# Where the first expert's second weights are loaded and split: during attention, or at its end and between the row gathers

### What does this kernel compute?

```python
# attention: x (8, 8, 512, 64), state (8, 8, 32, 64)
xread = softmax(x @ state.T / 8) @ state          # per batch and head
sread = softmax(state @ x.T / 8) @ x
x = concat([xread, sread], axis=2)                # 8 * (512 + 32) = 4352 rows of 512
...
# experts: w1 (8, 512, 1024), w2 (8, 1024, 512)
e = argmax(normalised(x) @ normalised(expert_emb).T / tau)      # one expert for each row
out[rows of e] = gate * (relu(x[rows of e] @ w1[e]) @ w2[e])
...
# dense pair: w_in (512, 2048), w_out (2048, 512)
h = out @ w_in
return (h * clip(h + 3, 0, 6) / 6) @ w_out
```

### Which lines change?

Set 0's `w1` chunks stay in attention, one for every fourth row read in place of every second. The raw `w2` chunks 4 and 5 are loaded once the row reads but one are done (`pe_xr` at 15 of 16), and are not split there. Behind the routing four gathers go ahead in place of six; then each further gather is followed by the split of one chunk and the load of the chunk two later, for set 0's chunks 4 to 7 and set 1's 0 to 7 in one row. The state's rows for the routing lie in the operand area, which the routing does not use otherwise, and SyncE no longer waits for set 0.

```diff
-        r_x = raw[:, 1, :].rearrange("p (t c) -> p t c", t=2)
+        r_x = ops[:, 4096:5120].bitcast(F32).rearrange("p (t c) -> p t c", t=2)
...
             sp.wait_ge(x_stored[1], STORES * (B - 1))
-            sp.wait_ge(w_ready, CHUNKS)
             last = P - NS
...
             load_early(0)
-            for n in range(CHUNKS):
-                if n + 1 < CHUNKS:
-                    pool.wait_ge(pe_xr, 2 * n + 1)
+            for n in range(KD):
+                if n + 1 < KD:
+                    pool.wait_ge(pe_xr, 4 * n + 3)
                     wait_count(pool, w_ready, n)
                     load_early(n + 1)
                 split_early(n)
+            pool.wait_ge(pe_xr, 2 * B - 1)
+            for n in range(KD, KD + 2):
+                pool.wait_ge(w_ready, n - 1)
+                load_early(n)
...
-            ahead = 6
+            ahead = 4
             for j in range(ahead):
                 gather_x(j)
-            for n in range(2):
-                load_early(CHUNKS + n)
-            for n in range(CHUNKS):
-                gather_x(ahead + n)
-                split_early(CHUNKS + n)
-                if n + 2 < CHUNKS:
-                    pool.wait_ge(w_ready, CHUNKS + n + 1)
-                    load_early(CHUNKS + n + 2)
-            for j in range(ahead + CHUNKS, SLOT_TILES):
+            for n in range(KD, 2 * CHUNKS):
+                gather_x(ahead + n - KD)
+                split_early(n)
+                if n + 2 < 2 * CHUNKS:
+                    pool.wait_ge(w_ready, n + 1)
+                    load_early(n + 2)
+            for j in range(ahead + 2 * CHUNKS - KD, SLOT_TILES):
                 gather_x(j)
```

### What does the profiler show before the change?

One profiled execution on the slowest core, in us unless ns is written; L12 is line 12 of the kernel. 1 busy time (PEld: TensorE's weight loads), 2 busy tenths in 40 slices (PEclk: granted clock), 3 DMA queues, 4 the chain that ended last, 5 costly groups with the idle time before them and its releaser, 6 DMA issues.

```text
span 1388.1 us, 20493 instructions
## 1 busy us (share of the span) xinstructions
PE 1327.4 (96%) x6719; PEld 1092.4 (79%) x6720; DVE 544.1 (39%) x990; ACT 301.1 (22%) x627; POOL 421.3 (30%) x345
## 2 busy tenths in 40 slices
PE   7883999999999999979999999999999999999998
PEld 4662788888888888857888888888888888888887
DVE  6885221222221222244443344434444344444443
ACT  4763122221221221241111111211111111111111
POOL 3330673665885335767020020100200102001010
PEclk9995999999999999999999999999999999999999
DMA  7991668934554333442010010000100101001000
GB/s 254 331 307 48 219 226 265 226 61 156 165 181 145 104 102 113 148 162 90 1 57 5 1 60 0 32 29 0 60 0 14 47 0 60 0 0 46 1 31 16
DMA packets 60302, 130.58 MB, mean 94 GB/s; under 512 B 11024, under 2 KB 19280, under 8 KB 60272
## 3 DMA queue, kind: packets, MB, share of 16 engines
q1 hardware_dynamic: 36560, 72.40, 15.8%
q0 software_dynamic: 12000, 36.55, 8.9%
q10 hardware_dynamic: 11712, 21.24, 5.2%
HBM read 91.24 MB, written 38.85 MB: 94 GB/s over the span
## 4 chain that ended last, share of the span: by engine, by line
PE 90%; DMA 4%; DVE 3%; issue 1%; SPq 1%; ACT 1%; DVEq 0%; ACTq 0%
PE PS L838 27%; PE PS L848 27%; PE PS L715 15%; PE PS L746 15%; DMA work<-in_x_reads 3%; PE PS L739 2%; PE PS L703 1%; PE PS L819 1%; PE PS L607 1%; PE PS L565 1%; DVE work L1151 0%; DVE work L1271 0%; DVE operands L1311 0%; SPq L375 0%; DMA work<-x_rows,slot_token 0%
## 5 line engine op out<-in xcount | busy, mean ns | idle before, releaser
L848 PE MATMUL PS<-weights,operands 128*128 128x512 f32 x1632 | 395.9, 390 | 0.8 <-DVE work L1340 0.6
L838 PE MATMUL PS<-operands,weights 128*128 128x512 f32 (+1 forms) x1728 | 395.8, 379 | 0.0
L838 PEld LDWEIGHTS PS<-operands,weights 128*128 128x128 f32 x1728 | 315.1, 189 | 61.8
L848 PEld LDWEIGHTS PS<-weights,operands 128*128 128x128 f32 x1632 | 304.0, 188 | 63.5 <-DVE work L1340 1.0
L531 POOL DMA_INDIRECT out<-work,sorted_words x32 | 31.4, 982 | 625.4 <-ACT work L1056 618.0
L1338 DVE TENSOR_SCALAR work<-PS 128x512 f32<-128x512 f32 (+1 forms) x144 | 95.3, 662 | 307.4 <-PE PS L838 307.4
L1050 ACT ACTIVATE operands<-work 128x512 fp32r<-128x512 f32 (+1 forms) x144 | 87.7, 609 | 590.0 <-DVE work L1340 590.0
L715 PE MATMUL PS<-weights,operands 128*128 x888 | 212.3, 395 | 1.1 <-DVE operands L1300 1.1
L746 PE MATMUL PS<-weights,operands 128*128 x888 | 212.1, 394 | 0.8 <-DVE operands L1311 0.8
L715 PEld LDWEIGHTS PS<-weights,operands 128*128 128x128 f32 x888 | 163.9, 188 | 34.8 <-issue 1.3
L746 PEld LDWEIGHTS PS<-weights,operands 128*128 128x128 f32 x888 | 163.9, 188 | 34.3 <-issue 1.0
(11 more groups left out here) (165 smaller groups left out, 795.2 us busy)
## 6 DMA issues: line engine op xcount, KB each, us to landing
raw_weights<-in_w SPq DMA_DIRECT2D x24, 512.0 KB, 3.5
work<-in_w SPq DMA_DIRECT2D x24, 512.0 KB, 3.3
y_slots<-work ACTq DMA_DIRECT2D x41, 256.0 KB, 2.2
x_slots<-work SPq DMA_DIRECT2D x39, 256.0 KB, 3.9
work<-x_slots ACTq DMA_DIRECT2D x39, 256.0 KB, 2.8
work<-in_x_reads SPq DMA_DIRECT2D x16, 577.0 KB, 6.4
work<-in_x_scores SPq DMA_DIRECT2D x16, 576.0 KB, 5.6
raw_weights<-in_w POOLq DMA_DIRECT2D x16, 512.0 KB, 4.4
```

The source lines that it names most:

```text
L838: mm = pe.matmul(PS[:, up_bank(s, f), 0:n], W[:, c0:c0 + P], y[k][:, 0:n], start=(k == 0 and y is yTh and w == W1H), stop=(k == KD - 1 and ...
L848: return pe.matmul(PS[:, 4 + t, :], g[f % 2][:, t * P:(t + 1) * P], W[:, c0:c0 + DM], start=(f == 0 and g is gh and w == W2H), stop=(f == ...
```

### What were the times without the change?

| what | value |
|---|---|
| median of three runs | 1388.93 us |
| profiled execution, its time / its span | 1389.86 us / 1388.1 us |
| granted TensorE clock, mean | 0.984 |
| busy TensorE / VectorE / ScalarE / GpSimd, share of the span | 96% / 39% / 22% / 30% |
| slices 1 to 4 of 40 (34.7 us each): busy TensorE, tenths | 7, 8, 8, 3 |
| the same slices: busy DMA, tenths | 7, 9, 9, 1 |
| the same slices: GB/s moved | 254, 331, 307, 48 |

### What happened to the run time?

The edit hardly moved the run time (+0.25%).

The changed kernel takes 1393.56 us (median of 14 runs, 1389.63 to 1395.91) against 1389.18 us before (14 runs beside it): ratio 1.0025, 95% interval 1.0016 to 1.0034. It is slower, where a small gain was forecast. The profiled execution took 1393.37 us, its span is 1391.6 us, 3.5 us more than before.

What follows compares the result with a forecast made beforehand. Loads of the values were taken to bound attention, then compute, one store, routing and unbroken TensorE work. 3.5 us gained less 1.0 less 1.4 gave about 1.1 us faster: 1387.8 us, 8 times in 10 between 1383.5 and 1391.5.

Steps and rivals of the forecast that it cites:

- Attention gains: In attention, four of eight weight loads leave; three count on the chain at an estimated 1.2 us each, 3.5 us gained.
- Two loads beside the store: At attention's end, two moved loads, 1 MB more beside the store of rows on the chain, should cost about 1 us.
- strongest other case: End loads delay the store by their full 3.4 us, attention gives back only 2 us; with the stall, 1391.7 us.
- The stall: First tile's second products: TensorE reaches the last chunk at 166.7, its split ends at 168.1; about 1.4 us lost.
- The second expert's weights in time: Behind routing, the second expert's weights come some 17 us later, expected still in time.
- The dropped wait for the first set's splits: Wait dropped with the state rows' new place: not the last one there, so counted as nothing.

### Why was the prediction wrong?

The change makes the kernel slower because two costs take more than attention gains. The two weight loads that were moved to attention's end double a store on the chain, from 3.05 to 6.35 us, and GpSimd then hands over the last weight chunk of the first tile late, so that TensorE stands for 1.8 us and loses 2.5 to 3.7 us in all. Each was shown by itself. With the two loads held back until the state's rows were in, and nothing else edited, the store took 3.01 us and the kernel 1389.6 us, 3 to 4 us less than the changed one (1392.6 and 1393.6 in two other sets of runs). With two gathers ahead of the splits instead of four the stall was gone and it took 1390.6 us, 2 to 3 us less. With both edits it took 1386.5 us, 0.27% below the kernel before. The prediction named all three places and which way each would go, and it mis-sized the two costs, both to the same side.

- **Attention gains, predicted 3.5 us: right in sum, partly by luck.** The store behind it was issued 2.9 us earlier in the first trace of the change and 3.1 to 6.2 us earlier in six more traces that share this part, all against one trace of the kernel before. That the gain is real is shown by the run with both edits, 3.0 us faster than the kernel before. It did not come as it was added up, though: three value loads on the chain were to be 1.2 us shorter each. In five of the seven traces six loads on the chain are 0.5 to 0.7 us shorter on average; in the other two, one of them the first trace of the change, the loads on it are as long as before, and fewer.
- **Two loads beside the store, predicted to cost 1 us: the step that failed most.** The 1 us had no row behind it; it amounts to most of the 1 MB fitting into idle transfer time (in the kernel before, the DMA engines were busy 0.36 and 0.73 of two stretches of 2 us beside the store). Measured, the store became 3.3 us longer (2.7 to 4.1 in five traces), about what 1 MB takes at the 305 GB/s that moved there (3.4 us, worked out). So about the whole of the loads' time fell on the store. They were issued 1.8 to 1.9 us ahead of it in all five traces; whether another lead would change that was not tried. The forecast's strongest other case had that 3.4 us and named 1391.7 us, but with a smaller gain in attention (2 us) and a stall of 1.4.
- **The stall, predicted 1.4 us: right in place, too small in price.** The end of the last split was forecast at 168.1 and came at 168.19; TensorE waited 1.82 us there, having reached that chunk at 166.51 (forecast 166.7), and 1.76 us in the second trace. But the wait cost more than itself. Measured from the first tile's first products to the third tile's, the stretch is 21.4 us before and 23.8 in the second trace of the change: 2.5 us for a wait of 1.8. The 24 products took 0.3 us more beside the wait (18 in 4.37 us and six in 1.65, against 5.73), and the next tile's products started 0.21 us after the end of the transposes, where before they started 0.24 us ahead of it. In the first trace it is 25.1 us, as the granted clock fell to 0.50 behind the wait, which is the lower of its two levels, 1.2 GHz.
- **The second expert's weights in time, predicted as no cost: right.** TensorE has no further wait for a split up to 600 us; the delay is 3.51 us at 172 us and 3.51 at 590. Its first chunk was split 14.6 us later than before (173.91 against 159.26), where some 17 was forecast.
- **The dropped wait for the first set's splits, predicted as nothing: in keeping with the traces.** In the kernel before the last of these splits ended at 99.31 us, well ahead of the store that SyncE waited for as well (107.15). It wasn't tried by itself.

The sum, from the first pair of traces: 2.9 us gained, 3.3 lost at the store, 0.2 gained at the first tile's rows, 3.7 lost at the stall with the clock behind it, so 3.9 us lost; the third tile starts 3.5 us late (the 0.4 us lost at the store are made up again by the first gather). The medians of the runs with the edits give a like sum: 3.0 us gained, 4.1 lost at the store and 3.1 at the stall, so 4.2 lost, against 4.4 measured for the change. Predicted were 1.1 us gained.

On the store, the Trainium skill, page "DMA: Bandwidth & Descriptors", section "Issuing engines are not separate DMA queues", says that transfers issued by different engines run on the same 16 DMA engines and interleave. The trace agrees: a store issued by SyncE took 3.05 us alone and 6.35 us beside loads issued by GpSimd.

What stays open: how often the clock falls behind the 1.8 us stall. It did in one of two traces of the changed kernel and not in the trace with the loads held back (1.6 us). So the fall is no fixed part of the loss. With 18 small matmuls of no use put in where TensorE had waited the clock stayed at 1.00 and the time was 1393.3 us, no better; its interval is too wide to say how often the fall comes.

### What carries over to other kernels?

Before moving transfers into a gap of the DMA engines, look for what is on the chain in that gap: here a store that the next stage waits for paid about the whole time of two loads issued 1.8 us ahead of it, and one wait, which held the loads back until the rows behind that store were in, avoided it. When splits are moved between other work of a serial engine, work out when the last of them ends against the first use, as the rows gave it here to 0.1 us, and then price a stall of TensorE above its length. A gain upstream is worth only what is left of it at the next wait.

### Hardware behaviour that was not expected

- Of two traces of the same kernel with the same wait of TensorE (1.82 and 1.76 us), the granted clock fell to 0.50 behind one and stayed at 1.00 behind the other. With six gathers ahead in place of four, a wait of 3.9 us, with one of 2.3 us shortly ahead, ended at 0.50 as well. The Trainium skill, page "TensorE: Matmul & The Clock Gate", section "What's actually happening", says that the window in which activity is watched runs freely and that the point of change therefore varies; it says so of the rise at a kernel's start. The two traces fit it for a fall too (0.50 behind one wait, 1.00 behind the other), but no run here shows that this is the reason.
- Even at full clock a stall of 1.8 us moved the next tile by 2.5 us.
- Removing four of eight 512 KB loads did not act on the chain in one way: in five of seven traces the six value loads on it became shorter (6.5 to 6.7 us on average, 7.2 before), in the other two they stayed at 7.2 and 7.3 us and fewer lay on it.
